# Last spans of two feed-forward layers cut into halves of 512 and 448 tokens, and some weight preparations moved

### What is the reference?

```python
qn = q / (np.linalg.norm(q, axis=1, keepdims=True) + 1e-06)
kn = k / (np.linalg.norm(k, axis=1, keepdims=True) + 1e-06)
s = kn.transpose(0, 2, 1) @ qn / tau
s = s - s.max(-1, keepdims=True)
a = np.exp(s)
a /= a.sum(-1, keepdims=True) + 1e-09
x = (v @ a).reshape(6080, 256)
# layer 1
r = np.maximum(x @ w_in1, 0.0)
x = (r * r) @ w_out1
# layer 2
h = x @ w_in2
out = (h * np.clip(h + 3.0, 0.0, 6.0) / 6.0) @ w_out2
```

### Which lines change?

The last span of each layer no longer has two halves of 480 tokens but a first half of 512 and a second of 448 (`LAST_REST`). Block products that read the second half alone (`T1`, `T3`, `B22`, and the `down` products of the second half) have 448 columns, the others 512. Where a sum mixes the two halves, the 64 missing tokens are zeros, written into `x_raw` by a memset on VectorE once per last span. The last stores follow the new widths. In the second layer the preparation of the last input forms (number 15) moves from step 48 to 51, of output weights 14 from step 48 to 50, and of output weights 15 from step 49 to 53. The matmul count stays as it was.

```diff
@@ -45,7 +45,7 @@
 
     PAIR = 2 * W
     PAIRS = -(-TOKENS // PAIR)
-    LAST_HALF = (TOKENS - (PAIRS - 1) * PAIR) // 2
+    LAST_REST = TOKENS - (PAIRS - 1) * PAIR - W
     STEPS = F // (2 * P)
     SPANS = 2 * PAIRS
     N = SPANS * STEPS
@@ -61,11 +61,23 @@
     OUT_ORDER = ((0, 1), (1, 1), (0, 0), (1, 0))
 
     STAGES = 6
-    FORMS_AT = {**{n: 2 + n for n in range(2, 6)}, **{41 + g: STEPS + g for g in range(STEPS)}}
-    WO_AT = {2: (3,), 3: (4, 5), 4: (6, 7), **{42 + g: (STEPS + g,) for g in range(STEPS)}}
-
-    def half(s):
-        return W if s % PAIRS < PAIRS - 1 else LAST_HALF
+    FORMS_AT = {**{n: 2 + n for n in range(2, 6)}, **{41 + g: STEPS + g for g in range(STEPS - 1)}, 51: 2 * STEPS - 1}
+    WO_AT = {2: (3,), 3: (4, 5), 4: (6, 7), **{42 + g: (STEPS + g,) for g in range(STEPS - 2)},
+             50: (2 * STEPS - 2,), 53: (2 * STEPS - 1,)}
+
+    X_SECOND = (T1, T3, B22)
+
+    def width(s, t):
+        return W if t == 0 or s % PAIRS < PAIRS - 1 else LAST_REST
+
+    def x_width(s, j):
+        return width(s, 1 if j in X_SECOND else 0)
+
+    def h_width(n, kk):
+        return width(n // STEPS, TILE_T[kk])
+
+    def tokens(s):
+        return width(s, 0) + width(s, 1)
 
     def base(s):
         return (s % PAIRS) * PAIR
...
@@ -287,16 +300,14 @@
                         load_wo2(g)
                 if s + 2 < SPANS:
                     load_x(s + 2)
-            w, at = half(SPANS - 1), base(SPANS - 1)
-            for i in range(2):
-                m, t = OUT_ORDER[i]
-                sp.wait_ge(out_ready, 4 * (SPANS - 1) + i + 1)
-                sp.dma_start(outT[m * P:(m + 1) * P, at + t * w:at + (t + 1) * w],
-                             out_t[:, m, t * w:(t + 1) * w]).then_inc(out_stored, 16)
+            at, end = base(SPANS - 1), tokens(SPANS - 1)
+            for m in range(CB):
+                sp.wait_ge(out_ready, 4 * (SPANS - 1) + m + 1)
+                sp.dma_start(outT[m * P:(m + 1) * P, at + W:at + end], out_t[:, m, W:end]).then_inc(out_stored, 16)
             sp.wait_ge(last_ready, 1)
-            sp.dma_start(outT[0:P, at:at + w], out_t[:, 0, 0:w]).then_inc(out_stored, 16)
+            sp.dma_start(outT[0:P, at:at + W], out_t[:, 0, 0:W]).then_inc(out_stored, 16)
             sp.wait_ge(out_ready, 4 * (SPANS - 1) + 3)
-            sp.dma_start(outT[P:C, at:at + w // 2], out_t[:, 1, 0:w // 2]).then_inc(out_stored, 16)
+            sp.dma_start(outT[P:C, at:at + W // 2], out_t[:, 1, 0:W // 2]).then_inc(out_stored, 16)
             sp.wait_ge(out_stored, 32 * (SPANS - 1) + 16 * 5)
 
         @block.gpsimd
...
@@ -311,14 +322,14 @@
         @block.scalar
         def _(act):
             def round_x(s, j):
-                w = half(s)
+                w = x_width(s, j)
                 if j in (B11, B21, B22):
                     act.wait_ge(x_loaded, 16 * (s + 1))
                     src = x_raw[:, 0 if j == B11 else 1, :]
-                    src = src[:, w:2 * w] if j == B22 else src[:, 0:w]
+                    src = src[:, W:W + w] if j == B22 else src[:, 0:w]
                 elif j == T2:
                     act.wait_ge(xt_ready, 4 * s + 3)
-                    src = x_raw[:, 0, w:2 * w]
+                    src = x_raw[:, 0, W:W + w]
                 else:
                     act.wait_ge(xt_ready, 4 * s + {T1: 1, T3: 2, T4: 4}[j])
                     src = sum_t[:, 1 if j == T3 else 0, 0:w]
...
@@ -487,21 +504,19 @@
             X_CHANGE = {0: (B11,), 1: (B21,), 2: (T1,), 3: (T2,), 4: (T3,), 5: (B22,), 6: (T4,)}
             for n in range(N):
                 s, g = divmod(n, STEPS)
-                w = half(s)
-                w_prev = half((n - 1) // STEPS) if n else w
                 second = n >= HALF_N
-                snap1(n, w)
+                snap1(n)
                 if n == 0:
...
@@ -566,26 +580,29 @@
                 dve.wait_ge(small_step, step[0])
 
             def add_x(s, j):
-                w = half(s)
+                w, w1 = W, width(s, 1)
                 c0, c1 = x_raw[:, 0, :], x_raw[:, 1, :]
                 if j == T1:
                     dve.wait_ge(x_loaded, 16 * (s + 1))
                     wait(dve, x_ready, FORMS * s)
-                    nc.vector.tensor_tensor(sum_t[:, 0, 0:w], c0[:, w:2 * w], c0[:, 0:w], ALU.subtract).then_inc(xt_ready, 1)
+                    if w1 < W:
+                        nc.vector.memset(x_raw[:, :, W + w1:2 * W], 0.0).then_inc(pad_zeroed, 1)
+                        dve.wait_ge(pad_zeroed, s // PAIRS + 1)
+                    nc.vector.tensor_tensor(sum_t[:, 0, 0:w], c0[:, W:W + w], c0[:, 0:w], ALU.subtract).then_inc(xt_ready, 1)
                 elif j == T3:
-                    nc.vector.tensor_tensor(sum_t[:, 1, 0:w], c1[:, w:2 * w], c0[:, w:2 * w], ALU.subtract).then_inc(xt_ready, 1)
+                    nc.vector.tensor_tensor(sum_t[:, 1, 0:w1], c1[:, W:W + w1], c0[:, W:W + w1], ALU.subtract).then_inc(xt_ready, 1)
                 elif j == T2:
                     dve.wait_ge(xt_ready, 4 * s + 2)
-                    nc.vector.tensor_tensor(c0[:, w:2 * w], c1[:, w:2 * w], sum_t[:, 0, 0:w], ALU.subtract).then_inc(xt_ready, 1)
+                    nc.vector.tensor_tensor(c0[:, W:W + w], c1[:, W:W + w], sum_t[:, 0, 0:w], ALU.subtract).then_inc(xt_ready, 1)
                 else:
                     dve.wait_ge(xt_ready, 4 * s + 3)
                     dve.wait_ge(x_ready, FORMS * s + T1 + 1)
-                    nc.vector.tensor_tensor(sum_t[:, 0, 0:w], c1[:, 0:w], c0[:, w:2 * w], ALU.subtract).then_inc(xt_ready, 1)
+                    nc.vector.tensor_tensor(sum_t[:, 0, 0:w], c1[:, 0:w], c0[:, W:W + w], ALU.subtract).then_inc(xt_ready, 1)
 
             def rest_x(s, j):
-                w = half(s)
-                src = {B11: x_raw[:, 0, 0:w], B21: x_raw[:, 1, 0:w], T1: sum_t[:, 0, 0:w], T2: x_raw[:, 0, w:2 * w],
-                       T3: sum_t[:, 1, 0:w], B22: x_raw[:, 1, w:2 * w], T4: sum_t[:, 0, 0:w]}[j]
+                w = x_width(s, j)
+                src = {B11: x_raw[:, 0, 0:w], B21: x_raw[:, 1, 0:w], T1: sum_t[:, 0, 0:w], T2: x_raw[:, 0, W:W + w],
+                       T3: sum_t[:, 1, 0:w], B22: x_raw[:, 1, W:W + w], T4: sum_t[:, 0, 0:w]}[j]
                 dve.wait_ge(x_hi_ready, FORMS * s + j + 1)
                 if s == 1 and j == B11:
                     dve.wait_ge(fa_ready, STEPS)
...
@@ -890,7 +909,7 @@
 
             def up(n, bank, a, b, first, last):
                 s, g = divmod(n, STEPS)
-                w = half(s)
+                w = x_width(s, b)
                 if s % PAIRS == 0:
                     pe.wait_ge(fa_ready, g + 1 + (STEPS if s else 0))
                 if g == 0:
@@ -906,8 +925,8 @@
                 if n < 0:
                     return
                 s, g = divmod(n, STEPS)
-                w = half(s)
                 f, t = TILE_F[kk], TILE_T[kk]
+                w = width(s, t)
                 if m == 0:
                     pe.wait_ge(g_ready[kk], n + 1)
```

More of the change, by code:

```diff
@@ L184, in channel_attention_mlps @@
         wo_ready = sem("wo_ready")
+        pad_zeroed = sem("pad_zeroed")
         xt_ready = sem("xt_ready")
@@ L225, in load_x @@
                 wait(sp, xt_ready, 4 * s)
-                n = 2 * half(s)
+                n = tokens(s)
                 sp.dma_start(x_raw[:, :, 0:n], src[:, base(s):base(s) + n].rearrange("(m p) n -> p m n", p=P)).then_inc(x_loaded, 16)
@@ L375, in copy_eT, with snap1 @@
                 nc.scalar.activation(eT_hi[:, :, m * P:(m + 1) * P], eT_ps[m], ACT.Copy).then_inc(eT_hi_ready, 1)
-            def snap1(n, w):
+            def snap1(n):
+                w = h_width(n, K11)
                 act.wait_ge(u_done[1], n + 1)
@@ L380, in snap1, with snap5 @@
                 nc.scalar.activation(snap[:, 0, 0:w], bank_x[n % 2][:, 0:w], ACT.Copy).then_inc(s1_ready, 1)
-            def snap5(n, w):
+            def snap5(n):
+                w = h_width(n, K12)
                 act.wait_ge(u_done[3], n + 1)
@@ L385, in snap5, with snap2 @@
                 nc.scalar.activation(snap[:, 1, 0:w], bank_y[:, 0:w], ACT.Copy).then_inc(s5_ready, 1)
-            def snap2(n, w):
+            def snap2(n):
+                w = h_width(n, K12)
                 act.wait_ge(u_done[4], n + 1)
@@ L390, in snap2, with relu @@
                 nc.scalar.activation(snap[:, 0, 0:w], bank_x[n % 2][:, 0:w], ACT.Copy).then_inc(s2_ready, 1)
-            def relu(n, kk, w):
+            def relu(n, kk):
+                w = h_width(n, kk)
                 bias = 0.0 if n < HALF_N else 3.0
@@ L407, in relu, with square @@
                 nc.scalar.activation(to, src, ACT.Relu, bias=bias).then_inc(relu_ready[kk], 1)
-            def square(n, kk, w):
+            def square(n, kk):
+                w = h_width(n, kk)
                 act.wait_ge(relu_ready[kk], n + 1)
@@ L413, in square, with round_g @@
                                      ACT.Square).then_inc(gate_ready[kk], 1)
-            def round_g(n, kk, w):
+            def round_g(n, kk):
```

(85 more changed lines are left out.)

### Where does the old version spend its time?

One profiled execution on the slowest core, in us unless ns is written; L12 is line 12 of the kernel. 1 busy time (PEld: TensorE's weight loads), 2 busy tenths in 40 slices (PEclk: granted clock), 3 DMA queues, 4 the chain that ended last, 5 costly groups with the idle time before them and its releaser, 6 DMA issues.

```text
span 1040.4 us, 13691 instructions
## 1 busy us (share of the span) xinstructions
PE 1034.5 (99%) x4590; PEld 860.6 (83%) x4590; DVE 785.6 (76%) x1238; ACT 728.5 (70%) x1278; POOL 0.9 (0%) x8
## 2 busy tenths in 40 slices
PE   9999999999999999999999999999999999999998
PEld 8878888888888888888887888888888888888887
DVE  5999877667667667668988878877877877886765
ACT  6797777677667667668877657666757667665655
POOL 0000000000000000000000000000000000000000
PEclk9999999999999999999999999999999999999999
DMA  9910020110101101102131101001011010000101
GB/s 354 327 42 0 2 82 1 41 41 1 41 1 41 39 1 41 61 0 72 41 102 49 41 1 41 8 34 41 1 42 41 1 38 25 17 1 1 41 1 39
DMA packets 21862, 46.63 MB, mean 45 GB/s; under 512 B 1824, under 2 KB 11040, under 8 KB 21792
## 3 DMA queue, kind: packets, MB, share of 16 engines
q1 hardware_dynamic: 21360, 45.10, 12.3%
q10 hardware_dynamic: 432, 0.65, 0.2%
HBM read 33.29 MB, written 12.45 MB: 44 GB/s over the span
## 4 chain that ended last, share of the span: by engine, by line
PE 98%; DVE 1%; ACT 1%; issue 0%; POOL 0%; DVEq 0%; ACTq 0%; POOLq 0%
PE sums L927 16%; PE sums L926 16%; PE sums L928 16%; PE bank_x L901 8%; PE bank_x L902 8%; PE bank_x L903 8%; PE sums L836 4%; PE bank_y L903 4%; PE bank_y L902 4%; PE bank_y L901 4%; PE bank_z L903 2%; PE bank_z L901 2%; PE bank_z L902 2%; PE bank_x L855 0%; ACT work L407 0%
## 5 line engine op out<-in xcount | busy, mean ns | idle before, releaser
L684 DVE SCALAR_TENSOR_TENSOR g_lo<-work,g_hi 128x512 fp32r<-128x512 f32 (+1 forms) x384 | 261.4, 682 | 51.8 <-ACT g_hi L418 46.1
L926 PE MATMUL sums<-g_hi,wo_hi 128*128 128x512 f32 (+1 forms) x768 | 297.6, 387 | 0.0
L927 PE MATMUL sums<-g_lo,wo_hi 128*128 128x512 f32 (+1 forms) x768 | 297.5, 387 | 0.0
L928 PE MATMUL sums<-g_hi,wo_lo 128*128 128x512 f32 (+1 forms) x768 | 297.5, 387 | 0.0
L407 ACT ACTIVATE work<-work 128x512 f32<-128x512 f32 (+1 forms) x192 | 120.4, 627 | 230.5 <-DVE work L660 184.2
L418 ACT ACTIVATE g_hi<-work 128x512 fp32r<-128x512 f32 (+1 forms) x384 | 235.7, 625 | 22.6 <-DVE work L678 13.0
L926 PEld LDWEIGHTS sums<-g_hi,wo_hi 128*128 128x128 f32 x768 | 144.1, 188 | 29.7 <-DVE g_lo L684 0.4
L927 PEld LDWEIGHTS sums<-g_lo,wo_hi 128*128 128x128 f32 x768 | 144.1, 188 | 28.7
L928 PEld LDWEIGHTS sums<-g_hi,wo_lo 128*128 128x128 f32 x768 | 144.1, 188 | 28.6
L660 DVE TENSOR_TENSOR work<-bank_x,work 128x512 f32<-128x512 f32 (+1 forms) x96 | 65.7, 684 | 83.8 <-PE bank_x L903 47.1
L678 DVE SCALAR_TENSOR_TENSOR work<-work 128x512 f32<-128x512 f32 (+1 forms) x144 | 98.3, 683 | 10.5 <-ACT work L407 0.9
(11 more groups left out here) (145 smaller groups left out, 1356.0 us busy)
## 6 DMA issues: line engine op xcount, KB each, us to landing
work<-vT SPq DMA_DIRECT2D x5, 1024.0 KB, 5.1
yT<-work SPq DMA_DIRECT2D x10, 512.0 KB, 2.9
work<-yT SPq DMA_DIRECT2D x5, 1024.0 KB, 5.1
outT<-work SPq DMA_DIRECT2D x10, 512.0 KB, 2.6
early<-k SPq DMA_DIRECT2D x8, 512.0 KB, 12.3
early<-q SPq DMA_DIRECT2D x8, 512.0 KB, 14.0
work<-w_in SPq DMA_DIRECT2D x4, 512.0 KB, 11.5
early<-w_out SPq DMA_DIRECT2D x4, 512.0 KB, 12.1
```

The source lines that it names most:

```text
L684: nc.vector.scalar_tensor_tensor(out=g_lo[:, kk, 0:w], in0=gate_t[:, kk, 0:w], scalar=(1.0 if n < HALF_N else 1.0 / 6.0), in1=g_hi[:, kk, ...
L926: nc.tensor.matmul(out, w_hi, a_hi, start=first, stop=False)
L927: nc.tensor.matmul(out, w_hi, a_lo, start=False, stop=False)
L928: ins = nc.tensor.matmul(out, w_lo, a_hi, start=False, stop=final)
```

### How fast was the old version?

| what | value |
| --- | --- |
| time, median of 3 runs (lowest to highest) | 1040.99 us (1040.97 to 1041.53) |
| the profiled execution's own time | 1042.25 us |
| its span in the profile | 1040.4 us |
| TensorE (PE) busy | 1034.5 us (99%) |
| weight loads (PEld) busy | 860.6 us (83%) |
| VectorE (DVE) busy | 785.6 us (76%) |
| ScalarE (ACT) busy | 728.5 us (70%) |
| granted TensorE clock | 1.00 of full speed |
| share of TensorE in the chain that ended last | 98% |
| VectorE busy, 800 to 900 us (inside layer 2) | 78.91 of 100 us |
| VectorE busy, 540 to 560 us (start of layer 2) | 17.35 of 20 us |
| TensorE starts further apart than 0.24 us, 540 to 580 us | 553.82, 554.15, 554.46; 556.09, 556.53, 556.88; 559.16, 559.90, 560.23; 562.54, 563.94, 564.28 |

### What was expected?

The prediction took the kernel to be bound by TensorE, through matmul pitch and gaps. It summed 1041.0 - 0.9 (widths) - 2.0 (moved preparations) + 0.15 (tail) to 1038.2 us, range 1036.5 to 1041.2.

### Faster or slower?

About level: a run takes 0.21% less time than it did.

The changed kernel takes 1038.88 us (median of 11 runs, 1038.5 to 1039.72), the kernel before 1040.99 us in the 11 runs beside it (1040.64 to 1042.6). The ratio is 0.9979, 95% interval 0.9971 to 0.9987, so 2.1 us less, and by the interval between 1.4 and 3.0 us. A second comparison on another occasion gave 0.9976 (0.9967 to 0.9986).

The account below looks back on a forecast made before the run.

Parts of the forecast that it names:

- the widths: Steady steps of the last spans: halves of 512 and 448 save 0.6 to 1.7 us in 16 steps, 0.9 taken.
- the moved preparations: Start of layer 2: three preparations moved to later steps remove about 2.0 of 2.4 us of TensorE gaps.
- the tail: End of the kernel: a 512-column last half loses 0.1 to 0.2 us, 0.15 in the sum.
- larger term: Start of layer 2: moving three preparations saves about 2.0 us of TensorE's gaps.
- only the pitch of matmuls and the gaps between them count: Whole kernel: TensorE bounds it at full granted clock, almost the whole chain of waits being matmuls; no size given.
- four gaps: Start of layer 2, 553.8 to 564.3 us: 0.19, 0.34, 0.62 and 1.29 us over TensorE's normal pitch.
- the extra work on VectorE: Step 51: some 2 us on top of a usual 8 in 10.2 us, perhaps giving back a few tenths.
- the longest gap: Start of layer 2: 1.29 us over pitch, TensorE waiting for a VectorE addition held up behind a late load.
- The pitch at 448 columns: Last spans: estimated at 0.200 to 0.203 us per matmul, giving 9.64 to 9.71 us a step.
- The way to the other side: Last spans: 0.2167 us is a floor, widths cost 16 x 0.24 = 3.8 us, total 1043 us; slower given 0.04.

### Why was the prediction right, and where its terms were off?

The prediction was 1038.2 us, from 1041.0 less 0.9 for the widths, less 2.0 for the moved preparations, plus 0.15 for the tail. Measured were 1038.88 and, on a second occasion, 1039.06 us, inside its range of 1036.5 to 1041.2 us and faster, as forecast, though only just beyond the 0.2% that it named. The mechanism of its larger term was right. That the whole sum came so near is in part luck: it had 2.75 us in all and the first pair of traces shows 2.8, but the widths brought 0.35 us less than forecast and the moved preparations 0.35 us more, and the two errors cancel.

The main cause of the gain is the moved preparation of the second layer's last weights. In step 49 of the steps 0 to 95, the second of layer 2, TensorE took 12.77 us where an undisturbed step takes 10.20; with the preparations moved it takes 10.23. With the moves alone and halves of 480 kept, step 49 took 10.25 us in two traces, and the stretch from the first matmul of the layers to the last was 975.0 and 975.1 us, against 977.4 before and 974.6 and 974.9 with the whole change. In time the moves alone gave ratios of 0.9989 and 0.9982, the whole change 0.9979 and 0.9976.

Point by point:

- That only the pitch of matmuls and the gaps between them count held. The clock was granted in full in both kernels, and the busy time of VectorE rose from 785.6 to 787.1 us while the kernel became faster.
- The gaps were read right: four gaps of 2.4 us in all, of which 2.0 were to go. Step 49 fell by 2.5 us, and 0.15 to 0.2 us came back in step 52 (10.20 to 10.35 and 10.39 us), one step later than the extra work on VectorE had been placed by the prediction. The net is 2.35 us.
- The reason given for the longest gap, an addition on VectorE behind the preparation of output weights 15, which waited for a late load, was right but told only a part. With that load alone made early and all work left in place, step 49 took 11.84 us: the late load was worth 0.9 us. The other 1.6 us went when the preparations themselves left steps 48 and 49: with the forms alone moved, step 49 took 10.88 us; with output weights 15 alone moved, 11.50; with all three, 10.23. Output weights 14 were never moved alone, so their share is not known. The two parts are linked: with the forms alone moved, ScalarE no longer waited for output weights 15 either. There the last copies of the sums, the stores behind them and the load behind the stores came 0.9 us earlier in the step, but ScalarE came to the load 1.0 us earlier too; what spared it the wait is that the load landed 3.2 us after its issue in place of 4.8, and why it did stays open.
- The term that failed is that for the widths, 0.6 to 1.7 us saved in the steady steps of the last spans. The pitch at 448 columns was estimated at 0.200 to 0.203 us and is 0.2029. But the sum took 512 columns at 0.2267 us, a pitch measured among matmuls that all have 512. Beside matmuls of 448 columns the mean at 512 is 0.2286 us, so a step takes 21 x 0.2029 + 24 x 0.2286 = 9.75 us, just what 45 matmuls of 480 columns took. With the widths alone the time did not change (ratio 1.0000, 0.9991 to 1.0008).
- The tail had the wrong sign: 0.1 to 0.2 us lost was forecast. The last eight `down` products took 5.10 in place of 5.30 us; 0.12 us of that is TensorE's wait for the last rests of the gate, 0.33 in place of 0.45 us, which VectorE now works out at 448 columns; the 3.6 us from the last matmul to the end of the span stayed. With 0.1 us at each of the two steps where the width changes, the widths are worth 0.4 us in the trace, where 0.75 were forecast with the tail.
- The way to the other side, a floor of 0.2167 us set by the weight load, is refuted by the 0.2029 us at 448 columns.

For the pitch, the Trainium skill ("TensorE: Matmul & The Clock Gate", section "Back-to-back issue gap") has N / 2.4 + 2.5 ns for an isolated gap at full clock, 189 ns at 448 columns and 216 ns at 512 by that formula. The traces here have 202.9 and 226.7 to 228.6 ns for pairs of a weight load and an fp32r matmul, 11 to 14 ns more. For a stream of such pairs the same section of the Trainium skill gives about 131 ns at 512 columns, without naming the type; no stretch here is near that. The measurement decides.

What stays open: the traces put 2.7 us on the whole change, 2.3 and 2.4 us on the moves alone and 1.8 us on moving the forms alone, the times 2.1 to 2.5 us, 1.0 and 1.8 us, and 0.2 us. The interval of the last (at most 1.1 us less) does not reach the traces' figure. The times of the kernel before range over 3 us (1040.01 to 1043.07 in one comparison of 33 runs), those of the kernel after over 1.2 us. The part ahead of step 0 alone moved between 58.6 and 59.5 us from trace to trace. How much of the missing microsecond lies there, and whether step 49 is at times shorter in the kernel before, no trace here shows.

### What carries over to other kernels?

In a kernel that keeps TensorE 99% busy, a gain of 0.2% can sit in a single step out of 96: measure each repeat of the loop by the starts of its matmuls, and look at the one that is longer than its neighbours before touching what they all share. A preparation placed in a crowded step can cost its own work and, with it, a wait for a load that is issued late (here 1.6 and 0.9 of 2.5 us); later steps with room took the same preparations for 0.15 to 0.2 us. A pitch read from a run of equal matmuls should not be put into a sum of mixed ones without a margin: here 2 ns on half of them was the whole gain expected.

### What did the runs show of the hardware that was not expected?

- The pitch of fp32r matmuls with a weight load each was 0.2028 us at 448 columns (in a run of 18 in the kernel after), 0.2167 at 480 and 0.2267 at 512, all at 2.4 GHz. In cycles that is 39, 40 and 32 above the number of columns: a run of matmuls of 512 columns is relatively the fastest of the three.
- It reaches this pitch only after a while. Behind 18 matmuls of 448 columns, the next six of 512 columns took 0.230 us each (40 cycles above the columns), the twelve behind them 0.2267. It is no chance of this one place: over the 12 such places that lie in the steps 41 to 46 and 89 to 94 of the kernel after, the first three took 0.232 us each on average, the next three 0.230, the twelve behind them 0.2264 to 0.2269, and the second trace of that kernel and the kernel with the widths alone have the same figures within 0.001 us. Why was not tried.
- The load of 256 KB of output weights, issued behind two stores of 480 KB, landed 4.4 to 5.2 us after its issue in four traces (4.8 and 4.7 in the kernel before, 4.4 with the widths alone, 5.2 with output weights 15 alone moved), but 3.2 us after it with the forms alone moved. The median of the eight such loads of the kernel before was 2.8 us, and its first, issued behind loads of 1024 KB and twice 128 KB, took 5.2. So standing behind larger transfers goes with a late landing, but how late varied by 2 us, and no run isolates the reason.
